# An attention and mixture-of-experts kernel: another order of loads at its beginning and of steps where attention ends

### What does this kernel compute?

```python
# attention: batch 8, 8 heads, 576 tokens, head size 64
scores = scale * np.matmul(q_c, k_c.transpose(0, 1, 2, 4, 3))      # chunks of 64
scores = scores - np.max(scores, axis=-1, keepdims=True)
attn = np.exp(scores)
attn = attn / (np.sum(attn, axis=-1, keepdims=True) + 1e-09)
out = np.matmul(attn, v_c)
x = np.ascontiguousarray(attn_out.transpose(0, 2, 1, 3)).reshape(B * S, H * D)   # 4608 x 512
# experts: E = 8, F = 1024
logits = x @ w_gate
e_idx = np.argmax(logits, axis=1)
...
for e in range(E):
    h = np.maximum(x[mask] @ w1[e], 0.0)
    ye = h @ w2[e]
    out[mask] = gate_w[mask, None] * eom[mask, e, None] * ye
# dense pair: 512 -> 2048 -> 512
h = x @ w_in
g = np.where(h > 0.0, h, alpha * (np.exp(np.minimum(h, 0.0)) - 1.0))
return (g @ w_out).astype(np.float32)
```

### What does the change do?

1. The first q and k tiles are loaded ahead of the two gate matrices, which now follow the fourth tile on SyncE's queue. ScalarE issues the first load of v only after the first q and k tile has landed.
2. The 1.5 MB of zeros for the first rows of the buffer are written by SyncE's queue behind the load of tile 13, with a semaphore of their own, and no longer by GpSimd behind the third tile's scores.
3. The early block reads its rows after 20 scattered tiles, not 24, and GpSimd issues that load eight iterations after the twentieth tile instead of nine after the twenty-fourth.
4. After the last tile's softmax ScalarE and VectorE follow lists written out by hand, in which the copies of attention, the routing of the last groups, the scaling of rows, the splits of weight pieces and the steps of the early block come in another order. VectorE makes the last attention output ahead of the early block's first rows.
5. TensorE follows with its own order: the second layer of the early block (`down`) starts with three of its four banks, the last rank matmuls and the first layer's part 3 come behind them, and only the fourth bank's part waits for the last copy of the ranks.

```diff
-    EARLY_GROUP = 5
+    EARLY_GROUP = 4
+    ZEROED_AT = 13
...
-            for a, w in enumerate((w_gate, w_output_gate)):
-                sp.dma_start(gates[:, :, a * E:(a + 1) * E], w.rearrange("(k p) e -> p k e", p=P)).then_inc(gates_loaded, 16)
+            def load_gates():
+                for a, w in enumerate((w_gate, w_output_gate)):
+                    sp.dma_start(gates[:, :, a * E:(a + 1) * E], w.rearrange("(k p) e -> p k e", p=P)).then_inc(gates_loaded, 16)
...
                 load_tile(n)
+                if n == LOADS - 1:
+                    load_gates()
+                if n == ZEROED_AT:
+                    sp.wait_ge(consts_made, 4)
+                    sp.dma_start(rows_dram[0:ZEROED, :].rearrange("(t p) d -> p t d", p=P),
+                                 zeros[:, :].unsqueeze(1).to_broadcast([P, ZEROED // P, DM])).then_inc(prefilled, 16)
                 if n >= TILES - STAGES:
                     load_piece(n - (TILES - STAGES), n - (TILES - STAGES), 0)
 
...
             pool.wait_ge(consts_made, 4)
-            pool.wait_ge(scores_made, 3)
-            pool.dma_start(rows_dram[0:ZEROED, :].rearrange("(t p) d -> p t d", p=P),
-                           zeros[:, :].unsqueeze(1).to_broadcast([P, ZEROED // P, DM])).then_inc(fills, 16)
             for it in range(ITERS):
                 g = group_after(it, 5)
...
                             if n == 0:
-                                pool.wait_ge(fills, 16)
+                                pool.wait_ge(prefilled, 16)
...
-                if it == EARLY_TILES + 9:
+                if it == EARLY_TILES + 8:
                     for i in range(SCATTERS):
                         pool.wait_ge(scattered[i], 16 * (EARLY_TILES // SCATTERS))
...
                 tokens = expert_table(pool, expert_row(following), (COUNT,))[0]
-                pool.wait_ge(fills, pool.snap(e * 16 + 32))
+                pool.wait_ge(fills, pool.snap(e * 16 + 16))
...
 
+            act.wait_ge(qk_loaded[0], 16)
             for n in range(LOADS - 3):
                 load_values(n)
...
-            for it in range(ITERS):
+            for it in range(TILES):
                 iteration(it)
-                if it == EARLY_AT - 3:
-                    early_rows(0)
-                if it == EARLY_AT - 2:
-                    early_rows(2)
-                if it == EARLY_AT:
-                    early_relu(0)
-                    first_piece(3)
-                if it == EARLY_AT + 1:
-                    early_relu(1)
-                if it == EARLY_AT + 2:
-                    early_relu(2)
-                    first_piece(4)
-                if it == EARLY_AT + 5:
-                    first_piece(5)
+            last = len(GROUPS) - 1
+            read_xT(TILES - 3)
+            read_pT(TILES - 1)
+            first_piece(0)
+            early_rows(0)
+            read_xT(TILES - 2)
+            gate_exps(last - 2)
+            read_logits(last - 1)
+            read_xT(TILES - 1)
+            read_ranks(last - 2)
+            early_rows(2)
+            first_piece(1)
+            read_logits(last)
+            first_piece(2)
+            scale_half(last - 2, 0)
+            early_relu(0)
+            scale_half(last - 2, 1)
+            gate_exps(last - 1)
+            read_ranks(last - 1)
+            early_relu(1)
+            first_piece(3)
+            early_relu(2)
+            gate_exps(last)
+            read_ranks(last)
+            scale_half(last - 1, 0)
+            scale_half(last - 1, 1)
+            first_piece(4)
             early_relu(3)
+            scale_half(last, 0)
+            scale_half(last, 1)
+            first_piece(5)
+            early_relu(4)
             first_piece(6)
-            early_relu(4)
+            early_relu(5)
             first_piece(7)
-            for f in range(5, FC):
+            for f in range(6, FC):
                 early_relu(f)
...
-            def iteration(it):
-                n, m, c, s = it, it - 2, group_after(it, 5), group_after(it, 7)
+            def iteration(it, choosing=True, placing=True):
+                n, m = it, it - 2
+                c, s = group_after(it, 5) if choosing else None, group_after(it, 7) if placing else None
...
                     dve.wait_ge(logits_read, c + 2)
+                    if c > ON_POOL:
+                        dve.wait_ge(z_made, c)
                     dve.tensor_reduce(top[:, 0:k, 0], lg[:, 0:k, 0:E], X_AXIS, ALU.max).then_inc(top_made, 1)
...
-                j = piece_at(it)
-                if j is not None:
-                    first_piece(j)
...
-            for it in range(ITERS):
+            for it in range(TILES + 2):
                 iteration(it)
-                if it == EARLY_AT - 3:
-                    early_rows(0)
-                if it == EARLY_AT - 2:
-                    early_rows(2)
-                if it == EARLY_AT:
-                    early_relu(0)
-                    dve.wait_ge(early_counted, 1)
-                    chain.then(dve.tensor_scalar(early_e[:, 0:1], early_count[:, :], float(NARROW), None, ALU.min))
-                if it == EARLY_AT + 1:
-                    first_piece(3)
-                    early_relu(1)
-                if it == EARLY_AT + 2:
-                    early_relu(2)
-                    first_piece(4)
-                if it == EARLY_AT + 3:
-                    dve.wait_ge(rows_placed, len(GROUPS))
-                    dve.tensor_copy(head[:, 0:1], next_row[:, 0, 0:1])
-                    dve.tensor_copy(head[:, 1:2], early_e[:, 0:1]).then_inc(head_made, 1)
-                if it == EARLY_AT + 5:
-                    first_piece(5)
+            early_rows(0)
+            first_piece(0)
+            iteration(TILES + 2, choosing=False)
+            early_rows(2)
+            first_piece(1)
+            iteration(TILES + 2, placing=False)
+            first_piece(2)
+            early_relu(0)
+            iteration(TILES + 4)
+            first_piece(3)
+            early_relu(1)
+            early_relu(2)
+            dve.wait_ge(early_counted, 1)
+            chain.then(dve.tensor_scalar(early_e[:, 0:1], early_count[:, :], float(NARROW), None, ALU.min))
+            iteration(TILES + 6)
+            dve.wait_ge(rows_placed, len(GROUPS))
+            dve.tensor_copy(head[:, 0:1], next_row[:, 0, 0:1])
+            dve.tensor_copy(head[:, 1:2], early_e[:, 0:1]).then_inc(head_made, 1)
+            first_piece(4)
             early_relu(3)
+            first_piece(5)
+            early_relu(4)
             first_piece(6)
-            early_relu(4)
+            early_relu(5)
             first_piece(7)
...
-            def down(b, first, f, size):
+            def down(b, first, f, size, parts=range(KC)):
 
                 pe.wait_ge(mid_split, first + (KC + f + 1 + 4))
                 if f == 0:
-                    if isinstance(b, int):
-                        pe.wait_ge(pT_read, TILES)
-                        pe.wait_ge(xT_read, TILES)
-                        pe.wait_ge(logits_read, len(GROUPS) + 1)
-                        pe.wait_ge(ranks_read, len(GROUPS) + 2)
                     pe.wait_ge(y_act, b + 1)
                     pe.wait_ge(y_dve, b + 1)
-                for d in range(KC):
+                for d in parts:
                     at = slice(DM + d * P, DM + (d + 1) * P)
                     last = three(acc[d][:, 0:size], (wa[0][:, f, at], wa[1][:, f, at]),
                                  (h_hi[f % 4][:, 0:size], h_lo[f % 4][:, 0:size]), f == 0, f == FC - 1)
-                last.then_inc(h_used, 1)
+                if KC - 1 in parts:
+                    last.then_inc(h_used, 1)
 
             iteration(TILES)
             transpose_early(0)
             transpose_early(1)
             iteration(TILES + 1)
+            iteration(TILES + 2)
             transpose_early(2)
             transpose_early(3)
-            iteration(TILES + 2)
+            route(TILES + 3)
             pe.wait_ge(mid_split, 2 * KC)
             up(0, 0, 0, NARROW)
-            iteration(TILES + 3)
             up(0, 0, 1, NARROW)
+            rank(TILES + 3)
             pe.wait_ge(x_made, TILES)
             up(0, 0, 2, NARROW)
+            pe.wait_ge(pT_read, TILES)
+            pe.wait_ge(xT_read, TILES)
+            pe.wait_ge(logits_read, len(GROUPS) + 1)
+            down(0, 0, 0, NARROW, range(KC - 1))
             rank(TILES + 5)
-            down(0, 0, 0, NARROW)
-            for f in range(3, FC + 2):
+            up(0, 0, 3, NARROW)
+            pe.wait_ge(ranks_read, len(GROUPS) + 2)
+            down(0, 0, 0, NARROW, range(KC - 1, KC))
+            down(0, 0, 1, NARROW)
+            for f in range(4, FC + 2):
                 if f < FC:
                     up(0, 0, f, NARROW)
                 if f == FC:
```

(56 more changed lines are left out.)

### Where does the old version spend its time?

One profiled execution on the slowest core, in us unless ns is written; L12 is line 12 of the kernel. 1 busy time (PEld: TensorE's weight loads), 2 busy tenths in 40 slices (PEclk: granted clock), 3 DMA queues, 4 the chain that ended last, 5 costly groups with the idle time before them and its releaser, 6 DMA issues.

```text
span 1389.0 us, 25584 instructions
## 1 busy us (share of the span) xinstructions
PE 1352.9 (97%) x9544; PEld 1205.8 (87%) x9545; DVE 584.4 (42%) x1113; ACT 446.4 (32%) x818; POOL 163.1 (12%) x264
## 2 busy tenths in 40 slices
PE   6999899999999999999999999999999999999996
PEld 5999899999999999988888888888888888888885
DVE  4777656254435343443423324333243333433332
ACT  2677444243334232332212213122132221222221
POOL 1444300000000000065100101001010010100101
PEclk9999899999999999999999999999999999999998
DMA  8898657154436333320200101001010010100000
GB/s 276 276 330 295 224 205 235 55 192 143 163 119 214 121 122 112 129 69 1 62 1 0 60 0 60 0 0 60 0 60 0 0 60 0 60 0 0 30 0 30
DMA packets 45621, 130.75 MB, mean 94 GB/s; under 512 B 6672, under 2 KB 14352, under 8 KB 45584
## 3 DMA queue, kind: packets, MB, share of 16 engines
q1 hardware_dynamic: 17760, 60.86, 12.9%
q0 software_dynamic: 14720, 48.28, 10.0%
q10 hardware_dynamic: 13104, 21.16, 4.5%
HBM read 91.69 MB, written 38.32 MB: 94 GB/s over the span
## 4 chain that ended last, share of the span: by engine, by line
PE 95%; issue 1%; DVE 1%; ACT 1%; DMA 1%; ACTq 0%; POOL 0%; SPq 0%; DVEq 0%; POOLq 0%
PE psum L1202 29%; PE psum L1204 28%; PE psum L1203 28%; PE psum L1136 2%; PE psum L1106 1%; PE psum L1087 1%; PE psum L1212 1%; PE psum L1098 1%; PE psum L1120 1%; ACT wa_hi L498 0%; DMA stage<-in_w_stream 0%; DMA qk<-in_qk_t 0%; PE psum L1149 0%; POOL out L486 0%; DVE wa_lo L741 0%
## 5 line engine op out<-in xcount | busy, mean ns | idle before, releaser
L704 ACT ACTIVATE elu<-psum 128x512 f32<-128x512 f32 x144 | 86.1, 598 | 551.5 <-PE psum L1204 551.5
L987 DVE TENSOR_SCALAR elu<-elu 128x512 f32<-128x512 f32 x144 | 62.1, 431 | 468.8 <-ACT elu L704 468.8
L1202 PE MATMUL psum<-wa_hi,h_hi 128*128 128x512 f32 x576 | 225.1, 391 | 0.0
L1203 PE MATMUL psum<-wa_lo,h_hi 128*128 128x512 f32 x576 | 224.2, 389 | 0.0
L1204 PE MATMUL psum<-wa_hi,h_lo 128*128 128x512 f32 x576 | 224.2, 389 | 0.0
L1203 PE MATMUL psum<-xs_lo,wb_hi 128*128 128x512 f32 x576 | 224.1, 389 | 0.0
L1204 PE MATMUL psum<-xs_hi,wb_lo 128*128 128x512 f32 x576 | 224.1, 389 | 0.0
L1202 PE MATMUL psum<-xs_hi,wb_hi 128*128 128x512 f32 x576 | 224.1, 389 | 0.0
L1202 PE MATMUL psum<-h_hi,wa_hi 128*128 128x272 f32 (+2 forms) x480 | 150.2, 313 | 5.2 <-ACT ranks L514 2.9
L1202 PE MATMUL psum<-xs_hi,wa_hi 128*128 128x272 f32 (+2 forms) x480 | 149.2, 311 | 0.4 <-DVE xs_lo L840 0.4
L1204 PE MATMUL psum<-xs_hi,wa_lo 128*128 128x272 f32 (+2 forms) x480 | 148.8, 310 | 0.0
(11 more groups left out here) (186 smaller groups left out, 1881.2 us busy)
## 6 DMA issues: line engine op xcount, KB each, us to landing
stage<-in_w_stream SPq DMA_DIRECT2D x80, 512.0 KB, 3.5
qk<-in_qk_t SPq DMA_DIRECT2D x36, 512.0 KB, 5.9
x_in<-rows_dram POOLq DMA_DIRECT2D x15, 768.0 KB, 5.9
y_dram<-y_out ACTq DMA_DIRECT2D x14, 768.0 KB, 5.6
v_in<-in_v ACTq DMA_DIRECT2D x36, 260.0 KB, 5.3
x_in<-y_dram POOLq DMA_DIRECT2D x8, 1024.0 KB, 5.6
rows_dram<-zeros POOLq DMA_DIRECT2D x8, 768.0 KB, 5.0
rows_dram<-zeros POOLq DMA_DIRECT2D x1, 1536.0 KB, 10.3
```

Of the source, the lines that this page charges most:

```text
L704: act.activation(elu_e[f % 2], mid[f % 4][:, :], ACT.Exp).then_inc(e_made, 1)
L987: dve.tensor_scalar(elu_e[f % 2], elu_e[f % 2], 1.0, -1.0, ALU.min, ALU.add).then_inc(t_made, 1)
L1202: pe.matmul(dst, a[0], b[0], start=first, stop=False)
L1203: pe.matmul(dst, a[0], b[1], start=False, stop=False)
```

### What were the times without the change?

| what | before |
|---|---|
| time, median of 3 runs | 1393.04 us |
| the profiled execution | 1390.43 us |
| its span in the profile | 1389.0 us |
| PE (TensorE matmul) busy | 1352.9 us, 97% |
| DVE (VectorE) busy | 584.4 us, 42% |
| ACT (ScalarE) busy | 446.4 us, 32% |
| POOL (GpSimd) busy | 163.1 us, 12% |
| share of PE in the chain of waits that ended last | 95% |

### What was predicted before the run?

TensorE was taken to bound the kernel. Savings of 5.1 + 1.0 + 1.0 - 0.5 = 6.6 us, taken from 1393.0 us, gave 1386.4 us, with a range of 1380.5 to 1391.0 us.

### What happened to the run time?

Change in run time: +0.46%.

| | before | changed |
|---|---|---|
| time, median of 21 runs | 1393.26 us | 1399.07 us |
| lowest and highest | 1391.25, 1395.71 us | 1392.10, 1404.47 us |
| ratio of the times, with its 95% interval | 1 | 1.0046 [1.0036, 1.0056] |
| the profiled execution, its span | 1390.43, 1389.0 us | 1401.2, 1399.8 us |
| PE busy | 1352.9 us | 1360.3 us |

The change made the kernel slower by 0.46%; a gain of 6.6 us had been forecast. The changed kernel also scatters more: its runs lie within 12.4 us, those of before within 4.5 us, and the profiled execution is 2.1 us above its median.

The account below looks back on a forecast made before the run.

Parts of the forecast that it names:

- the read after 20 tiles: Early block's rows read after 20 tiles: claimed to free no wait that the profile rows show, so counted as nothing.
- The strongest way to a slower kernel: Zeros delay q and k by about 5 us, and ScalarE and VectorE hold up the early block: 8 us back, 1394.5 us.
- The new order: Between last attention tiles and early block: 4.4 us of waits plus 1.7 us of clock off, 1.0 us back: 5.1 us saved.
- 1.0 us of new short waits: Around the early block: 1.0 us given back, as ScalarE and VectorE do routing and splits ahead of its rows.
- The first load: At the start, first q and k issued ahead of the gate loads should land 1.0 us earlier.
- The zeros: No longer competing near the start: 1.0 us for a shorter "issue" pause; between q and k loads: 0.5 us taken off.

### Why was the prediction wrong?

**Main cause.** The kernel became 5.8 us slower (1393.26 to 1399.07 us) because the early block's read was moved up from the twenty-fourth tile to the twentieth. GpSimd works through one list in order. The read waits there for the scatters before it (5.4 us) and the next scatter waits for the read to land (7.7 us of idle), and the one-hot copy of tiles 24 to 27, without which TensorE's attention loop cannot go on, came to stand behind both. VectorE had that one-hot ready at 120.3 us, and GpSimd copied it at 131.2 us. TensorE waited 8.5 us for it and then ran at 0.50 of its clock up to 135 us and at 0.76 in the 5 us behind that. With the read alone moved back the kernel took 1388.02 us, 11.1 us less; with the read alone moved up in the kernel before it took 1405.4 us, 12.0 us more, with the same 8.5 us wait. With the one-hot made by VectorE instead, and the read left after 20 tiles, the wait was gone and the kernel took 1392.9 us; the 4.9 us that it stays above 1388.02 us go with a scatter that had also stood behind the read, and with a clock of 0.50 from 130 to 145 us.

The Trainium skill, in "Perfetto Trace Analysis", section "Tensor Engine Instruction (MATMUL, LD_WEIGHTS)", says of ScalarE, VectorE and GpSimd that they are strictly first in, first out. The trace agrees: GpSimd issued nothing between 118.5 and 126.1 us, while the one-hot copy, which needed nothing of the read, was made at 131.2 us, behind it.

**The step that failed.** The prediction said that the read after 20 tiles frees no wait that the rows show, and put it at nothing. It cost 0.75% alone (12.0 us between the medians) and 0.78% in the changed kernel (11.1 us). That it frees no wait was half of the question. It asked which wait the earlier read removes and not what the read is moved in front of. The parts for an answer were there: in the kernel before the read's own wait, its landing and the scatter behind it take GpSimd from 120 to 131 us, and the last copy that TensorE needs of it is made at 118.9 us, 6 us ahead of the read. The strongest way to a slower kernel was looked for in zeros that delay q and k and in ScalarE's and VectorE's lists. Neither was it: with the zeros back at the start the changed kernel still took 1398.66 us, and the kernel before, with its old lists, lost its 12.0 us by the read alone. (That way was priced at 8 us and 1394.5 us; 1386.4 and 8 are 1394.4 us.)

**The new order (5.1 us forecast).** It was to take off two waits, 1.5 us for a one-hot and 2.9 us for the copy of the ranks, and 1.7 us of slow clock, for 1.0 us of new short waits. Both waits and that slow clock did go, but the order alone took 1390.89 us, ratio 0.9989 [0.9978, 0.9999], about 1.4 us. The term that was mis-sized is the 1.0 us: TensorE waited 3.2 us for the second block's rows, and 0.8, 0.7, 0.6 and 0.4 us besides, in this place 5.7 us in all, more than the 5.1 us of the kernel before. What is left of the gain is the clock. The kernel before ran at 0.66, 0.67 and 0.65 in three of the four stretches of 5 us between 135 and 155 us, of which the forecast counted one. By TensorE's busy time in them this is 4.0 us, an estimate. With the new order alone these stretches ran at 1.00, and those from 160 to 170 us at 0.85 and 0.81, which costs 1.2 us by the same estimate. So 2.7 us of clock less 0.6 us of waits leave 2.1 us, beside 1.4 us between the medians and 2.2 us between the profiled spans. The sum took TensorE's next limit as far away; it was just behind the one removed, since the read of the second block's rows must wait until all scatters have landed, and began 2.4 us later than before.

**The first load (1.0 us forecast).** Right in direction and too small. Only the earlier issue, 2.15 to 1.11 us, was counted. The load was also shorter, 3.25 us instead of 5.49 us, with no gate loads ahead of it and the first load of v held back, so the first scores began at 4.50 us instead of 7.78 us. In time, the kernel with early load and new order took 4.0 us less than that with the order alone between the medians (1386.88 and 1390.89 us), and 0.19%, or 2.6 us, less by the ratios (0.9970 and 0.9989, whose intervals overlap by a little). Which of the two, the gates or v, makes the load shorter was not tried.

**The zeros (0.5 us net forecast).** They were to give 1.0 us at the start, and to cost 0.5 us between the q and k loads. So small a sum cannot be told from what was measured: with the read after 24 tiles, late and early zeros gave ratios of 0.9968 and 0.9970; with the read after 20 tiles 1.0046 and 1.0040. The cost had another path than the one forecast. No profile shows TensorE waiting for a q and k tile after the first. Instead GpSimd's first scatter waited for the late zeros to land, 6.7 us in the kernel with the read after 24 tiles, and the one-hot copy that TensorE needs stood behind it, as it later stood behind the read. TensorE waited 2.6 us near 50 us there, 1.9 us in the changed kernel, with a slow clock behind it. A gain at the start is not sure: with late zeros and the read after 24 tiles TensorE had no pause near 20 us and ran at 1.00 up to 40 us, but the changed kernel, with late zeros too, paused for 1.7 us and ran at 0.50 from 25 to 35 us.

**The sum, redone.** By the ratios the order takes off 0.11%, the first load 0.19% and the zeros 0.02%, 0.32% in all, and the early read makes the kernel 0.78% slower (1.0046 over 0.9968), which leaves the measured 0.46%. Without the read the three others gave 0.32%, or 4.5 us (5.4 us between the medians). That this is near the 6.6 us forecast is in part luck: the order gave less than a third of its 5.1 us, and the first load more than twice its 1.0 us.

### What carries over to other kernels?

When a step moves up in an engine's list, write down what it is moved in front of and who waits for that, not only whom the step itself serves. A DMA read that waits for writes and is waited for can cost its whole round trip (here 5.4 and 7.7 us of idle time on GpSimd) to all that stands behind it; so can a scatter that waits for zeros. When a wait is taken off the busiest engine, look for the next one of the same chain, here the rows of the next block, before counting the gain. Give the load that the first instruction needs the DMA engines alone: here it was issued 1.0 us earlier and took 2.2 us less.

### What did the runs show of the hardware?

The early read of 768 KB landed 9.6 us after its issue in the changed kernel, where it fell into a stretch with a DMA share of about 1.0, and 5.2 us in the kernel before, where the share was 0.46. In the kernel before with the earlier read alone, TensorE's wait of 8.5 us ended at 131.1 us, and its clock was 0.50 up to 140 us and 0.80 in the 5 us behind that, though TensorE was busy for nearly all of that time.

The Trainium skill, in "TensorE: Matmul & The Clock Gate", section "What's actually happening", says that the throttled clock is the default and that activity lifts it. The traces agree behind a wait: the clock was at 0.50 behind the wait of 8.5 us and rose to 1.00 again once TensorE had been at work for some time. At the start of the kernel the rows of the clock do not show it, the times of the matmuls do. The profile of the kernel before has 1.00 from its first stretch on, yet a group of 32 value matmuls took 1.12 us at 14.2 us and 0.69 us at 17.1 us; in the changed kernel such a group took 1.09 us at a clock of 0.50 and 0.65 us at 1.00.

TensorE's pause in "issue" near 20 us, some 4 us after it enters its attention loop, went from nothing to 3.4 us between the profiles of different kernels, with 0 to 15 us of slow clock behind it. It came with the late zeros (1.7 us) and with the early ones (2.7 and 3.4 us), and in one profile with late zeros not at all. What sets it was not found. Each kernel has one profile, so it may differ between executions of one kernel as well, and be a part of why the changed kernel's runs differ by more than those of before; that was not tried.
